# Reordering small attention steps and DMA issues in the first feed-forward units of a fused delta-rule attention and two-layer feed-forward kernel

**Profiler page.** One profiled execution on the slowest core, in us unless ns is written; L12 is line 12 of the kernel. 1 busy time (PEld: TensorE's weight loads), 2 busy tenths in 40 slices (PEclk: granted clock), 3 DMA queues, 4 the chain that ended last, 5 costly groups with the idle time before them and its releaser, 6 DMA issues.

```text
span 1050.2 us, 24211 instructions
## 1 busy us (share of the span) xinstructions
PE 990.0 (94%) x10752; PEld 821.9 (78%) x10752; DVE 408.2 (39%) x693; ACT 302.9 (29%) x599; POOL 207.8 (20%) x337
## 2 busy tenths in 40 slices
PE   2179999999999999999999999999999999999998
PEld 2178899778778878878888788888888888888886
DVE  3966644435434534543256521322312312312222
ACT  2225333333323333332345421221212211212211
POOL 1186481039307703920000000000000000000000
PEclk9999999999999999999999999999999999999999
DMA  7656423431441052130054010100100100100000
GB/s 230 190 158 190 141 74 87 131 92 52 123 134 62 31 147 86 51 107 23 2 175 156 1 61 1 49 12 1 61 1 1 61 1 1 61 1 0 31 1 31
DMA packets 74392, 73.88 MB, mean 70 GB/s; under 512 B 53168, under 2 KB 53296, under 8 KB 74288
## 3 DMA queue, kind: packets, MB, share of 16 engines
q1 hardware_dynamic: 68624, 64.99, 20.9%
q10 hardware_dynamic: 5664, 7.34, 2.2%
HBM read 56.59 MB, written 15.73 MB: 69 GB/s over the span
## 4 chain that ended last, share of the span: by engine, by line
PE 87%; POOL 4%; DVE 4%; DMA 2%; issue 1%; SPq 1%; ACT 0%; ACTq 0%; DVEq 0%; POOLq 0%
PE bank L887 86%; POOL prod L395 2%; POOL tinv L398 2%; DVE first_tinv L398 1%; DVE first_prod L395 1%; DMA tri_scratch<-gram 1%; SPq L414 1%; PE bank L1016 1%; DMA k_dim<-in_kt 0%; DMA first_tri<-tri_scratch 0%; DVE h_lo L853 0%; DMA tri<-tri_scratch 0%; DMA inv_scratch<-tinv 0%; POOL tri L389 0%; SPq L406 0%
## 5 line engine op out<-in xcount | busy, mean ns | idle before, releaser
L887 PE MATMUL bank<-x_hi,w_hi 128*128 128x512 f32 (+1 forms) x768 | 294.5, 383 | 1.2 <-DVE x_lo L828 1.2
L887 PE MATMUL bank<-x_lo,w_hi 128*128 128x512 f32 (+1 forms) x768 | 289.1, 376 | 0.0
L887 PE MATMUL bank<-x_hi,w_lo 128*128 128x512 f32 (+1 forms) x768 | 288.7, 376 | 0.0
L887 PE MATMUL bank<-h_hi,w_hi 128*128 128x512 f32 (+1 forms) x552 | 210.8, 382 | 4.8 <-DVE h_lo L853 4.8
L887 PE MATMUL bank<-h_lo,w_hi 128*128 128x512 f32 (+1 forms) x552 | 204.8, 371 | 0.0
L887 PE MATMUL bank<-h_hi,w_lo 128*128 128x512 f32 (+1 forms) x552 | 204.8, 371 | 0.0
L871 DVE TENSOR_TENSOR stage<-bank,stage 128x512 f32<-128x512 f32 x72 | 49.8, 692 | 318.5 <-ACT stage L741 318.5
L887 PEld LDWEIGHTS bank<-x_hi,w_hi 128*128 128x128 f32 x768 | 144.4, 188 | 29.5 <-DVE x_lo L828 1.6
L887 PEld LDWEIGHTS bank<-x_hi,w_lo 128*128 128x128 f32 x768 | 144.5, 188 | 26.6
L887 PEld LDWEIGHTS bank<-x_lo,w_hi 128*128 128x128 f32 x768 | 144.6, 188 | 24.7
L847 DVE TENSOR_TENSOR stage<-stage,bank 128x512 f32<-128x512 f32 (+1 forms) x112 | 68.4, 611 | 224.2 <-ACT stage L714 224.2
(11 more groups left out here) (84 smaller groups left out, 577.6 us busy)
## 6 DMA issues: line engine op xcount, KB each, us to landing
w_raw<-in_w SPq DMA_DIRECT2D x12, 576.0 KB, 3.8
k_dim<-in_kt SPq DMA_DIRECT2D x12, 512.0 KB, 4.7
q_dim<-in_qt SPq DMA_DIRECT2D x12, 512.0 KB, 3.8
k_prep<-in_kt SPq DMA_DIRECT2D x10, 512.0 KB, 3.9
x1s<-in_w ACTq DMA_DIRECT2D x12, 384.0 KB, 5.1
k_sq<-in_ky SPq DMA_DIRECT2D x12, 384.0 KB, 4.4
v_tok<-in_vy SPq DMA_DIRECT2D x12, 384.0 KB, 3.8
x_scratch<-x1s SPq DMA_DIRECT2D x18, 256.0 KB, 3.0
```

What stands on the lines that cost most here:

```text
L887: return pe.matmul(dst, lhsT, rhs, start=start, stop=stop, **kw)
```

**Timings so far.**

| | us |
|---|---|
| median of 3 runs | 1052.85 (1051.96 to 1054.27) |
| the profiled execution | 1051.96 |
| its span | 1050.2 |
| TensorE matmul busy | 990.0 (94%) |
| TensorE weight load busy | 821.9 (78%) |
| VectorE busy | 408.2 (39%) |
| ScalarE busy | 302.9 (29%) |
| GpSimd busy | 207.8 (20%) |

**Reference program.**

```python
for t in range(S):
    y[:, :, t] = np.einsum('bhd,bhde->bhe', q[:, :, t], state)
    v_old = np.einsum('bhde,bhd->bhe', state, kt)
    state = state + bt[:, :, :, None] * np.einsum('bhd,bhe->bhde', kt, vt - v_old)
...
h = np.maximum(x @ w_in, 0.0)             # d_ff 2048
x = h * h @ w_out
...
g = x @ w_gate                            # d_ff 1536
out = (g / (1 + np.exp(-g)) * (x @ w_val)) @ w_out2
```

**Patch.** Stages of the plan move by one to four slots (sq 3 from slot 16 to 12, root 3 from 19 to 17, root 2 from 11 to 10, sq 4 from 24 to 23, scale 2, 3 and 4 by one slot). In SyncE's list the stores of the triangles of chunk 4 go ahead of the load of k_sq for chunk 3, and the store and the loads of the inverses of pair 1 go behind the stores of chunk 5's triangles, with the load of pair 2's triangles between them. The tile scrap, which is cleared once and holds one value for loading activation tables, shrinks from 256 to 32 columns.

```diff
-        scrap = sb(ctx, "scrap", [P, 256])
+        scrap = sb(ctx, "scrap", [P, 32])
...
                 put(10, "G", 4)
-                put(11, "root", 2)
+                put(10, "root", 2)
                 put(12, "DZ", 1)
-                put(16, "sq", 3)
+                put(12, "sq", 3)
                 put(15, "Y", 1)
                 put(16, "G", 5)
-                put(19, "root", 3)
+                put(17, "root", 3)
                 put(18, "DS", 1)
                 put(20, "X", 0, 2)
                 put(21, "X", 0, 3)
-                put(23, "scale", 2)
-                put(24, "sq", 4)
+                put(22, "scale", 2)
+                put(23, "sq", 4)
...
             elif u == 1:
                 put(1, "Y", 2)
+                put(2, "scale", 3)
                 put(3, "DS", 2)
-                put(3, "scale", 3)
...
-                put(23, "scale", 4)
+                put(22, "scale", 4)
...
             load_prep(5)
+            store_both(4)
             load_ky(3)
-            store_both(4)
+            load_q(2)
+            load_prep(6)
+            store_both(5)
+            load_ktok(2)
+            load_ky(4)
             store_inverses(1)
-            load_q(2)
+            load_triangles(2)
             load_inverses(1, 0)
             load_inverses(1, 1)
-            load_prep(6)
-            load_ktok(2)
-            load_ky(4)
-            store_both(5)
-            load_triangles(2)
```

**Estimate beforehand.** TensorE was taken to bound the kernel, so only its waits in the first feed-forward unit could be won. 1052.85 + 3.2 (new stall) - 1.0 (give-back) = 1055.05 us; predicted 1055.0 us, range 1051.8 to 1057.0.

**Outcome.** The kernel now needs 2.4% more time.

| | before | after |
|---|---|---|
| median, us | 1053.56 (1051.96 to 1055.04) | 1078.87 (1077.59 to 1081.54) |
| span of the profiled execution, us | 1050.2 | 1079.0 |
| TensorE matmul busy, us | 990.0 | 1012.5 |
| TensorE's mean granted clock | 0.999 | 0.993 |

The ratio is 1.0244, with a 95% interval of 1.0216 to 1.0272: 25 us slower, where the forecast was 1055.0 us. TensorE's instructions are the same and stand in the same order, and yet it is busy 22.5 us longer. That alone says that a new wait can't be the whole of it.

What follows compares the result with a forecast made beforehand.

Steps and rivals of the forecast that it cites:

- the shorter scrap tile: At the kernel's start: shrinking scrap takes at most 0.2 us off a memset that nothing waits for.
- The stall from the earlier squaring: First feed-forward unit, near 90 us: ScalarE waits for chunk 3's k_sq, TensorE starts about 95.5 not 92.31; 3.2 us lost.
- The mis-sized term: Chunk 3's k_sq load: out at about 89.5 us behind four stores, 4.2 us to landing, lands at 93.8 us.
- stall and give-back: First feed-forward unit: 3.2 us lost near 90 us, 1.0 us won back at 110 to 130 us.
- The give-back of 1.0 us: At 110 to 130 us: 1.0 us won of TensorE's 1.79 us idle, as both ScalarE stalls go.
- ScalarE's two stalls: Waits for transfers before squaring k_sq at 112.49 us (2.46 us) and the lane root at 117.57 us (2.62 us); both expected gone.
- the later load of the inverses: Load at about 117 us, the multiplication that reads it near 119 us; claimed to be no loss.

**Why the prediction was wrong.**

**The main cause was dismissed in a sentence.** The prediction said of the shorter scrap tile that it takes at most 0.2 us off a memset at the start. That is the step that failed: it looked at the instruction that writes the tile and put the tiles declared behind it, which move by 896 bytes per partition, at nothing without a reason. With the shorter scrap alone the kernel took 1069.86 us, 1.49% more than before (about 16 of the 25 us): the weights came to lie at a distance from the streamed x and h that leaves 128 when divided by 256 bytes, and the 512-column matmuls then ran at a slower pace. The last 1962 of them took 457.96 us in place of 446.68 (233.4 ns each in place of 227.7), and the first layer's five 512-column units lost another 6.9 us in that execution. Three more layouts bear it out, by the same 1962 matmuls: with the streamed tiles moved instead of the weights, to the same remainder, they were slow (457.37 us); with everything shifted together they were fast (446.70 us), and so they were at another distance that is a multiple of 256 bytes (446.67 us).

**The stall from the earlier squaring was right, and too small.** The prediction said that squaring chunk 3's k four slots earlier makes ScalarE wait for a load that now stands behind four stores, so that TensorE loses 3.2 us. The mechanism is the one seen. The mis-sized term is the load: out at 90.88 us, 2.3 us behind the first store's issue, it landed after 6.1 us where 4.2 were taken from the old trace; TensorE waited 5.58 us in place of 0.69, 4.9 us more. The longer landing goes with the new order: in the three traces that have it this load took 5.2 to 6.1 us, in the five with the old order 3.6 to 4.4 us. What slows it has no run of its own; the DMA engines were busy for a share of 0.92 or more in each us from 90 to 94 us.

**The clock was left out of the sum.** A wait of this length let the granted clock fall to 0.50, and a round that takes 6.3 us took 10.2, 3.9 us more, in the profiled execution of the full change; with the new order alone it took 7.6. The prediction had a wait of about 4 us in it (3.2 on top of 0.69) and no term for what follows one. With the new order alone the kernel took 1059.75 us, 0.53% more than before, where the prediction had 2.2 us for stall and give-back together. With the one squaring put back in its old slot and the rest of the new order kept it took 1053.99 us, ratio 0.9997 (0.9982 to 1.0012): within that interval the whole loss of the order hangs on this one move.

**The give-back of 1.0 us didn't come.** ScalarE's two stalls did shrink, from 2.46 to 1.14 us and from 2.62 us to none. But the prediction held that the later load of the inverses is no loss, and it is a small one: they go out at 122.39 us where about 117 was forecast, and TensorE waits 1.01 us for them, 2.0 us with the squaring put back. It also passed over the scalings of chunks 3 and 4, which went from odd slots to even ones. (A round has two slots.) An even slot stands ahead of the h_lo of its round, an odd one behind it. VectorE after, then TensorE after:

```profile
143.16 1.50 DVE L780 TENSOR_TENSOR v_tok<-v_tok,norm 128x768 f32<-128x768 f32 x1
144.59 0.84 DVE L853 TENSOR_TENSOR h_lo<-stage,h_hi 128x256 fp32r<-128x256 f32 x1
```

```profile
145.49 0.39 PE L887 MATMUL bank<-h_hi,w_hi 128*128 128x256 f32 x1 [1.11 <-DVE h_lo L853]
```

The wait is 1.1 us here, and 0.8 us at the next scaling; both are there in all three traces with the new order (0.5 to 1.1 us) and at most 0.4 us before. Removed waits and new ones come out even within the interval above.

**The sum.** 1.0149 by 1.0053 is 1.0203, and 1.0244 was measured. The 0.4% between lies within the three intervals taken together. The traces also show a longer fall of the clock in the full change (0.66 against 0.91 in 90 to 110 us, behind a wait of 5.6 against 4.6 us); that this is the difference has no run of its own. The profiled execution of the full change has the lowest mean clock of its five (0.993, the others 0.995 and 0.996), so its trace shows more of the half clock than is usual.

**What to carry to other kernels.**

Changing a tile's size moves all tiles behind it, so a "harmless" tile belongs in the sum: compare the pace of back-to-back matmuls in the two traces before looking for waits, since here 11.6 of the lost us stand in a stretch without any. Declare tiles so that the distance between streamed operand and weights stays a multiple of 256 bytes per partition; this is shown for fp32r, 128x128 weights and 512 columns only. In a planned order, don't put work that needs a fresh load ahead of a copy that TensorE needs next: a wait of 5 us costs its own length, and then what runs at half clock behind it.

**What the runs showed of the hardware.**

The distance between the two operands of a matmul in SBUF changes its pace: 226.7 ns between starts at remainder 0 by 256 bytes (five traces), 232.4 to 232.9 ns at remainder 128 (three traces), for 512 columns at full clock, and the same with all other engines and the DMA at rest. The weight loads of the second layer kept their 188 ns, and VectorE and ScalarE, on tiles that didn't move, their durations (692 and 691 ns, 598 ns). The 256-column matmuls of units 0 and 1 weren't slowed: 119.5 to 119.7 ns between starts at remainder 0, 118.6 to 118.8 ns at remainder 128. Remainders other than 0 and 128 weren't tried, nor was what in the memory or the engine does it. The Trainium skill, "TensorE: Matmul & The Clock Gate", section "Step-by-step: what each phase is for", says that the engine has two independent read ports, and that loading the next weights takes no read bandwidth from the running matmul; no run here separates the loads from the streamed reads, but the pace depends on where the two operands lie to each other, by 2.5%, so that the two don't run wholly apart.

When the clock first rises is a matter of the execution, as far as these traces show: the first feed-forward matmul, at 67 to 69 us, took 0.38 or 0.39 us before, with the short scrap alone and with scrap at 64 columns, but 0.58 us after and, with the old order, with everything shifted. With the later rise go the 1.4 us by which the profiled execution after is late before the new wait begins; with everything shifted, where the order is the old one, the same round (at 90.86 us, 89.21 us before) is 1.7 us late. The profile's granted clock doesn't tell it there (it reads 1.00 from 64 to 68 us after, where the matmul takes 0.58 us), so that the durations of the matmuls have to be looked at as well.
